# Clustered attention and two MLPs on one core: small attention tasks split into single instructions, and the one-hots' transposes moved within step 7

### What is the reference?

```python
def _attn_ref(q, k, v, centroids):          # B, H, S, D = 2, 8, 768, 64; 16 clusters a head
    ...
    q_assign = np.argmax(np.einsum('bhsd,hcd->bhsc', q_n, c_n), axis=-1)
    k_assign = np.argmax(np.einsum('bhsd,hcd->bhsc', k_n, c_n), axis=-1)
    mask = q_assign[:, :, :, None] == k_assign[:, :, None, :]
    scores = scale * np.matmul(q, k.transpose(0, 1, 3, 2))
    scores = np.where(mask, scores, -1000000000.0)
    scores = scores - np.max(scores, axis=-1, keepdims=True)
    attn = np.exp(scores)
    attn = attn / (np.sum(attn, axis=-1, keepdims=True) + 1e-09)
    return np.matmul(attn, v).astype(np.float32)
...
# then, on x = attention output as 1536 x 512:
#   softplus(x @ w_in) @ w_out, and a second MLP with a rational function
#   P(h) / Q(h) between its two products (512 -> 2048 -> 512, float32)
```

### What was edited?

Each of the small tasks that had two instructions in one step now has one in each of two steps: the maximum and the comparison of `find_cluster` (steps 1 and 2 where both were in step 2), the mask rows (steps 7 and 8), ScalarE's high halves of the context (2 and 3, 10 and 11 where they were in 3 and 9) and VectorE's low halves (both in step 4 as before, one before and one behind the copy; 10 and 11 where both were in 10). The weight pieces move from steps 2 and 8 to 1 and 9. VectorE makes the inverse directly after the guard in every step, and on even steps its small task now comes before its copy of the transposed tile. On TensorE the one-hots are transposed behind step 7's own transposes and not before them.

```diff
--- before.py
+++ after.py
@@ -363,8 +363,8 @@
                     set_centroids(g + 2)
                 if ahead and t == 4:
                     low_k(g + 1)
-                if t in (2, 8):
-                    low_of_piece(2 * g + t // 8, t // 8)
+                if t in (1, 9):
+                    low_of_piece(2 * g + t // 9, t // 9)
 
             set_centroids(0)
             low_k(0)
@@ -463,17 +463,16 @@
                 act.wait_ge(stage_loaded[slot], 16 * landed)
                 act.activation(win_hi[:, bass.ds(i * PIECE, PIECE)], stage[:, slot], ACT.Copy).then_inc(win_hi_done, 1)
 
-            def mask_rows(g):
+            def mask_rows(g, odd):
 
                 act.wait_ge(cl_turned, g + 1)
                 if not isinstance(g, int) or g > 0:
                     act.wait_ge(placed[0], PLACED * g)
                     act.wait_ge(placed[1], PLACED * g)
                 tokens = clT[:].rearrange("r (m o n) -> r m o n", o=2, n=P)
-                for odd in range(2):
-                    rows = slice(4 * C * odd, 4 * C * odd + 4 * C)
-                    act.activation(tokens[:, :, odd], bank_o[rows, 0, 0:HALF].rearrange("r (m n) -> r m n", n=P),
-                                   ACT.Identity, bias=mask_bias[rows], scale=mask_scale[rows]).then_inc(cl_masked, 1)
+                rows = slice(4 * C * odd, 4 * C * odd + 4 * C)
+                act.activation(tokens[:, :, odd], bank_o[rows, 0, 0:HALF].rearrange("r (m n) -> r m n", n=P),
+                               ACT.Identity, bias=mask_bias[rows], scale=mask_scale[rows]).then_inc(cl_masked, 1)
 
             def exps(g, t):
                 act.wait_ge(max_done, TILES * g + t + 1)
@@ -494,12 +493,11 @@
                                bank_t[:, 0, 0:HALF].rearrange("p (j q) -> p j q", q=P),
                                ACT.Copy).then_inc(turn_copied[0], 1)
 
-            def context_hi(g, h):
+            def context_hi(g, h, half):
                 act.wait_ge(pv_done, 2 * g + h + 1)
-                for half in range(2):
-                    to, at = out_row(h, 0), out_row(h, half)
-                    act.activation(x_hi[to:to + D, bass.ds(x_col(g, half), HALF)], bank_o[at:at + D, h, 0:HALF],
-                                   ACT.Copy).then_inc(ctx_hi, 1)
+                to, at = out_row(h, 0), out_row(h, half)
+                act.activation(x_hi[to:to + D, bass.ds(x_col(g, half), HALF)], bank_o[at:at + D, h, 0:HALF],
+                               ACT.Copy).then_inc(ctx_hi, 1)
 
             def att_step(g, t, first=False, ahead=True):
                 odd = t % 2 == 1
@@ -510,22 +508,23 @@
                     copy_turned(g, t - LAG)
                 if ahead and t == 0:
                     copy_scores(g + 1)
-                if t in (2, 8):
-                    high_piece(2 * g + t // 8, t // 8, g + 1)
-                if not first and t in (3, 9):
-                    context_hi(g - 1, t // 9)
+                if t in (1, 9):
+                    high_piece(2 * g + t // 9, t // 9, g + 1)
+                if not first and t in (2, 3, 10, 11):
+                    context_hi(g - 1, t // 10, t % 2)
                 if ahead and t == 4:
                     high_k(g + 1)
                 if ahead and t == 5:
                     high_q(g + 1)
-                if ahead and t == 7:
-                    mask_rows(g + 1)
+                if ahead and t in (7, 8):
+                    mask_rows(g + 1, t - 7)
 
             high_k(0)
             high_q(0)
             act.wait_ge(consts_made, 1)
             copy_scores(0)
-            mask_rows(0)
+            for odd in range(2):
+                mask_rows(0, odd)
             for t in range(TILES):
                 att_step(0, t, first=True)
             with act.Fori(1, PAIRS - 1) as g:
@@ -536,7 +535,8 @@
             for t in range(LAG):
                 copy_turned(PAIRS, t - LAG)
             for h in range(2):
-                context_hi(PAIRS - 1, h)
+                for half in range(2):
+                    context_hi(PAIRS - 1, h, half)
 
 
             def log_part(c, f):
@@ -672,16 +672,17 @@
                 if part == 0:
                     dve.wait_ge(cl_back, g + 1)
                     dve.tensor_reduce(cl_max[:], scores, AX_X, ALU.max).then_inc(cl_chain, 1)
+                if part == 1:
                     dve.wait_ge(cl_chain, 3 * g + 1)
                     dve.tensor_tensor(cl_is[:], scores, groups(cl_max[:]), ALU.is_equal).then_inc(cl_read, 1)
-                if part == 1:
+                if part == 2:
                     dve.wait_ge(cl_read, g + 1)
                     dve.tensor_tensor(cl_is[:], cl_is[:], rank[:].unsqueeze(1).broadcast_to([P, 4 * QT, C]),
                                       ALU.mult).then_inc(cl_chain, 1)
-                if part == 2:
+                if part == 3:
                     dve.wait_ge(cl_chain, 3 * g + 2)
                     dve.tensor_reduce(cl_first[:], cl_is[:], AX_X, ALU.max).then_inc(cl_chain, 1)
-                if part == 3:
+                if part == 4:
                     dve.wait_ge(cl_chain, 3 * g + 3)
                     if not isinstance(g, int) or g > 0:
                         dve.wait_ge(cl_turned, g)
@@ -712,13 +713,12 @@
                 dve.tensor_copy(probsT[:, h, QT // 2:QT, m * P:(m + 1) * P],
                                 bank_t[:, 1, 0:HALF].rearrange("p (j q) -> p j q", q=P)).then_inc(turn_copied[1], 1)
 
-            def context_lo(g, h):
-                for half in range(2):
-                    to, at = out_row(h, 0), out_row(h, half)
-                    cols = bass.ds(x_col(g, half), HALF)
-                    dve.wait_ge(ctx_hi, 4 * g + 2 * h + half + 1)
-                    dve.tensor_tensor(x_lo[to:to + D, cols], bank_o[at:at + D, h, 0:HALF],
-                                      x_hi[to:to + D, cols].bitcast(F32), ALU.subtract).then_inc(ctx_lo, 1)
+            def context_lo(g, h, half):
+                to, at = out_row(h, 0), out_row(h, half)
+                cols = bass.ds(x_col(g, half), HALF)
+                dve.wait_ge(ctx_hi, 4 * g + 2 * h + half + 1)
+                dve.tensor_tensor(x_lo[to:to + D, cols], bank_o[at:at + D, h, 0:HALF],
+                                  x_hi[to:to + D, cols].bitcast(F32), ALU.subtract).then_inc(ctx_lo, 1)
 
             def att_step(g, t, first=False, ahead=True):
                 late = not (first and t < 1)
@@ -726,28 +726,23 @@
                 row_max(g, t)
                 if late:
                     guard(g, t - 1)
+                    inverse(g, t - 1)
                 if odd and not (first and t < LAG):
                     copy_turned(g, t - LAG)
-                if late:
-                    inverse(g, t - 1)
+                if ahead and t in (1, 2, 3, 5, 6):
+                    find_cluster(g + 1, (1, 2, 3, 5, 6).index(t))
+                if not first and t in (4, 10, 11):
+                    context_lo(g - 1, t // 10, t % 2)
+                if ahead and t in (7, 8):
+                    low_q(g + 1, t - 7)
                 if not odd and not (first and t < LAG):
                     copy_turned(g, t - LAG)
-                if ahead and t == 2:
-                    find_cluster(g + 1, 0)
-                if ahead and t == 3:
-                    find_cluster(g + 1, 1)
-                if ahead and t == 5:
-                    find_cluster(g + 1, 2)
-                if ahead and t == 6:
-                    find_cluster(g + 1, 3)
-                if not first and t in (4, 10):
-                    context_lo(g - 1, t // 10)
-                if ahead and t in (7, 8):
-                    low_q(g + 1, t - 7)
+                if not first and t == 4:
+                    context_lo(g - 1, 0, 1)
 
             low_q(0, 0)
             low_q(0, 1)
-            for part in range(4):
+            for part in range(5):
                 find_cluster(0, part)
             for t in range(TILES):
                 att_step(0, t, first=True)
@@ -761,7 +756,8 @@
             for t in range(LAG):
                 copy_turned(PAIRS, t - LAG)
             for h in range(2):
-                context_lo(PAIRS - 1, h)
+                for half in range(2):
+                    context_lo(PAIRS - 1, h, half)
 
             def split_g(s, f, g):
 
@@ -967,10 +963,10 @@
                     cluster_scores(g + 1)
                 if ahead and t == 1:
                     turn_scores(g + 1)
+                if not (first and t < LAG) and t - LAG < (TILES if scoring else 0):
+                    turn(g, t - LAG)
                 if ahead and t == 7:
                     turn_clusters(g + 1)
-                if not (first and t < LAG) and t - LAG < (TILES if scoring else 0):
-                    turn(g, t - LAG)
 
             cluster_scores(0)
             turn_scores(0)
```

### Where does the old version spend its time?

The page is one execution under the profiler, slowest core; times in us unless marked ns, Lnnn a source line. Parts: engine busy times, 40 slices in busy tenths (PEclk is TensorE's granted clock), DMA queues, the critical chain, the costliest instruction groups (busy, mean ns, idle before and its releaser), DMA issues.

```text
span 816.7 us, 13537 instructions
## 1 busy us (share of the span) xinstructions
PE 773.3 (95%) x4337; PEld 667.9 (82%) x4337; DVE 554.4 (68%) x1055; ACT 491.6 (60%) x973; POOL 335.7 (41%) x352
## 2 busy tenths in 40 slices
PE   2898998998999999999999999989999999999997
PEld 1666665665666899999999999989998998999996
DVE  3768878878877663433343355567888888888885
ACT  2667777777776433433343343356777777777774
POOL 2536546545554690000000036655444444445443
PEclk9999999999999999999999999999999999999999
DMA  5665565565551240000000024410001001000001
GB/s 151 147 153 122 135 161 130 127 161 139 117 124 62 65 116 1 2 1 1 0 0 0 0 89 121 124 53 1 1 1 40 0 1 39 0 0 21 17 0 39
DMA packets 24465, 50.26 MB, mean 62 GB/s; under 512 B 3952, under 2 KB 6000, under 8 KB 24432
## 3 DMA queue, kind: packets, MB, share of 16 engines
q1 hardware_dynamic: 24432, 49.86, 23.8%
HBM read 26.25 MB, written 3.15 MB: 36 GB/s over the span
## 4 chain that ended last, share of the span: by engine, by line
PE 64%; DVE 15%; ACT 9%; issue 7%; DMA 2%; POOL 2%; DVEq 0%; ACTq 0%; SPq 0%; POOLq 0%
PE bank_s L1053 23%; PE bank_t L1010 12%; PE bank_o L1010 12%; PE bank_t L934 6%; PE bank_o L952 5%; DVE el_q L849 5%; PE bank_s L921 4%; DVE el_q L842 2%; DVE neg_max L692 2%; DVE el_p L845 2%; ACT el_r L605 2%; ACT el_r L607 2%; DMA q_op<-q_hi 2%; ACT probs L482 1%; ACT clT L475 1%
## 5 line engine op out<-in xcount | busy, mean ns | idle before, releaser
L341 POOL TENSOR_SCALAR probs<-probs,row_inv 128x768 f32<-128x768 f32 x96 | 92.6, 965 | 128.6 <-DVE row_inv L705 128.6
L482 ACT ACTIVATE probs<-bank_s,neg_max 128x768 f32<-128x768 f32 x96 | 86.5, 901 | 38.4 <-DVE neg_max L692 37.9
L934 PEld LDWEIGHTS bank_t<-ident,probs 128*128 128x128 f32 x576 | 63.9, 142 | 48.0 <-issue 28.8
L692 DVE TENSOR_REDUCE neg_max<-bank_s 128x1 f32<-128x768 f32 x96 | 91.3, 951 | 13.9 <-PE bank_s L921 12.3
L387 POOL TENSOR_TENSOR win_lo<-stage,win_hi 128x512 fp32r<-128x512 f32 x16 | 21.3, 1330 | 191.7 <-DVE win_hi L799 191.7
L921 PE MATMUL bank_s<-k_op,q_op 80*128 80x384 f32 (+1 forms) x384 | 94.8, 370 | 4.7 <-DMA k_op<-clT 4.2
L934 PE MATMUL bank_t<-ident,probs 128*128 128x128 f32 x576 | 83.6, 282 | 12.9 <-ACT probsT L493 12.2
L407 POOL TENSOR_TENSOR el_q<-el_a,el_v 128x384 f32<-128x384 f32 x64 | 66.7, 1042 | 69.1 <-ACT el_v L586 69.1
L413 POOL TENSOR_TENSOR g_lo<-el_q,g_hi 128x384 fp32r<-128x384 f32 x64 | 65.3, 1021 | 62.0 <-ACT g_hi L596 62.0
L1010 PE MATMUL bank_o<-x_hi,win_lo 128*128 (+1 forms) x256 | 86.1, 336 | 0.0
L1010 PE MATMUL bank_t<-x_hi,win_lo 128*128 (+1 forms) x256 | 86.1, 336 | 0.0
(11 more groups left out here) (110 smaller groups left out, 1722.0 us busy)
## 6 DMA issues: line engine op xcount, KB each, us to landing
stage<-in_w SPq DMA_DIRECT2D x32, 256.0 KB, 3.1
stage<-in_m SPq DMA_DIRECT2D x32, 256.0 KB, 2.7
k_op<-k_hi SPq DMA_DIRECT2D x32, 192.0 KB, 3.2
q_op<-q_hi SPq DMA_DIRECT2D x16, 384.0 KB, 4.5
raw_q<-in_qT SPq DMA_DIRECT2D x8, 384.0 KB, 3.3
raw_k<-in_kT SPq DMA_DIRECT2D x8, 384.0 KB, 3.8
k_op<-k_lo SPq DMA_DIRECT2D x16, 192.0 KB, 4.8
q_op<-q_lo SPq DMA_DIRECT2D x16, 192.0 KB, 4.8
```

What stands on the lines that cost most here:

```text
L341: pool.tensor_scalar(probs[:, t % 4], probs[:, t % 4], row_inv[:, t % 4:t % 4 + 1], 1.0, ALU.mult, ALU.mult).then_inc(normed, 1)
L482: act.activation(probs[:, t % 4].rearrange("p (i n) -> p i n", i=2), bank_s[:, 2 * (t % 2):2 * (t % 2) + 2, 0:HALF], ACT.Exp, bias=neg_max ...
L692: dve.tensor_reduce(neg_max[:, t % 4:t % 4 + 1], bank_s[:, 2 * (t % 2):2 * (t % 2) + 2, 0:HALF], mybir.AxisListType.XY, ALU.max, negate=Tr ...
L934: last = pe.transpose(bank_t[:, i, j * P:(j + 1) * P], probs[:, t % 4, k:k + P], ident[:])
```

### How long did it take before?

| | |
|---|---|
| median of 3 runs | 818.71 us (817.6 to 819.44) |
| profiled execution | 818.47 us, span 816.7 us |
| TensorE matmul busy | 773.3 us (95%) |
| VectorE busy | 554.4 us (68%) |
| ScalarE busy | 491.6 us (60%) |
| GpSimd busy | 335.7 us (41%) |

### What happened to the run time?

The edit cost 1.2% of the run time.

| | before | changed |
|---|---|---|
| median of 5 runs each | 819.44 us (817.6 to 820.46) | 828.32 us (827.45 to 828.58) |
| ratio to before | | 1.0121, 95% interval 1.0107 to 1.0135 |
| profiled span | 816.7 us | 826.8 us |
| one pair of heads, cluster scores to cluster scores | 30.43 us | 32.28 us |

The change makes the kernel 1.2% slower; the ratio is an estimate over all runs and not the quotient of the two medians (1.0108). All of it lies in attention: the first MLP's first product starts at 269.84 us before and at 279.58 us after, 9.7 us later, and what follows takes 546.9 and 547.2 us.

The account below looks back on a forecast made before the run. Attention was taken as bound in turn by TensorE and VectorE. A loss of 2.3 us less a gain of 0.7 gave 1.6 us for six pairs, about 9 us, taken as 8: likeliest 827 us, range 815 to 832.

Parts of the forecast that it names:

- The chain at steps 10 and 11: Attention, steps 10 and 11: context low halves wait for ScalarE's high halves, delaying transposes and cluster scores; 2.3 us a pair lost.
- stalls of 1.0 us at the transposes: Step 10: the second transposes wait for VectorE's transposed copy, now behind the low half; about 1.0 us of TensorE idle.
- 0.6 at the cluster scores: Step 11: VectorE's low half ends near 174.4, where the next cluster scores could start at 173.8; 0.6 us.
- 0.7 behind ScalarE's copy of these: After step 11: the late row maximum delays ScalarE's copy of the next cluster scores; another 0.7 us.
- the gains: Attention: one-hots behind step 7's transposes and a cluster instruction before VectorE's copy save time; 0.7 us a pair by step 10.
- The sum, 1.6 us a pair: Attention: 2.3 us lost minus 0.7 gained, for six pairs, less in the last; about 9 us, taken as 8.
- The MLP stages do not change: The MLP stages: claimed to stay as they were, with no change.

### Why was the prediction right, and where it missed?

The change made the kernel 1.2% slower (ratio 1.0121), 828.3 us against 819.4, and 827 had been forecast. The main cause is that ScalarE's high halves of head 1's context and VectorE's low halves, which read them, now fall in the same step. With only the high halves moved a step earlier the kernel took 816.0 us, ratio 0.9964 to the kernel before against 1.0121 for the whole change: 1.6 points. A pair then took 30.45 us, against 32.28 with the whole change and 30.43 before, so this alone takes off the whole loss of a pair; a smaller second cost, from VectorE's inverse made ahead of its copy, is then balanced by the change's gains: with the inverse back behind the copy alone the ratio fell from 1.0121 to 1.0065, 0.6 points.

- **The chain at steps 10 and 11 was forecast at 2.3 us a pair: mechanism right, size a little high.** Forecast were stalls of 1.0 us at the transposes, 0.6 at the cluster scores and 0.7 behind ScalarE's copy of these. The first two were 0.74 and 0.81 us; the third was 0.42 (from the cluster scores to their transposes 2.44 us before, 2.86 after). From step 10's scores to the next pair's step 2, a pair takes 10.17 us before and 11.89 after: 1.72 us.

  With this one part put into the kernel before, and nothing else, the kernel took 826.8 us (ratio 1.008, 1.0042 to 1.0117), and a pair 31.68.
- **Of the gains 0.7 us a pair were forecast to reach step 10: wrong, none did.** From step 2's scores to step 10's, TensorE took 20.26 us before and 20.37 after. The gain is there in the parts: with nothing changed but the one-hots' transposes, moved behind step 7's own, the kernel took 814.6 us and 0.56 us a pair less. The step that failed took for granted that VectorE's instructions keep their lengths when moved, and that the inverse can go ahead of the copy for nothing. With the inverse made ahead of the copy, GpSimd's scaling starts before VectorE's multiplication, which rose from 0.54 to 1.03 us in the mean; q's low halves rose from 0.58 to 0.77 and the comparison for the one-hots, which now starts earlier within GpSimd's 1.83 us subtraction, from 0.83 to 1.06. Summed over a pair that is 0.49 + 2 x 0.19 + 0.23 = 1.1 us on VectorE. The wait that the one-hots had caused at step 7 (0.78 us) became a wait for ScalarE's copy at the same step (1.00 us), as the row maxima came late.

  The trace shows the pattern behind it: started at 154.79 beside a scaling that ran from 154.48 to 155.39, the multiplication ended at 155.79; where VectorE started first it was GpSimd that took longer, 1.15 and not 0.91 us. The Trainium skill, SBUF — State Buffer, section "Who interferes with whom", says that a VectorE instruction with two inputs in SBUF contends with a GpSimd instruction that reads SBUF, and that issue order decides which of the two blocks. The trace agrees: the one that starts second is the longer in both orders.

  The experiments show the price of the inverse's place. The changed kernel with the inverse behind the copy on odd steps alone came to 824.3 us, ratio 1.0065 against 1.0121; with the high halves early as well, 812.0 us, ratio 0.9909 against 0.9964. There a pair took 29.69 us against 30.43 before: 0.74 us of gain, the size that had been forecast, once the chain and the inverse's place were out of the way.
- **The sum, 1.6 us a pair, fits partly by luck.** Measured were 1.85 us a pair (30.43 to 32.28). The loss was sized 0.6 us too high and the gain 0.8 too high, and the two errors nearly cancel. The step from there to the time was lucky as well: the sum gave about 9 us and 8 were taken without a reason, while in the profiled executions five pairs lost 8.9 us, the rest of attention behind them 2.95, and the first pair, which the forecast left as it was, gained 2.3, from a cause that no run shows.
- **The MLP stages do not change: right.** They take 546.9 us before and 547.2 after.

How the last half per cent divides was not tested by a run of its own: putting the inverse back behind the copy shortens two of VectorE's instructions a pair (the multiplication and the first low half of q), lets its copy start earlier on odd steps, lengthens the comparison to 1.63 us and delays GpSimd's scaling, all at once. The timelines give a reading, which is no test. From step 3's row maximum to the next, VectorE takes 2.55 us with the inverse ahead and 1.92 with it behind; 0.46 of the 0.63 us is the shorter multiplication, and the rest its earlier start. From step 2's scores to step 10's TensorE takes 20.37 and 19.54 us.

### What carries over to other kernels?

When a task is handed from one engine to another and split on both sides, keep the reader a step behind the writer: here writer and reader in the same step cost 1.8 us a pair, because the reader's wait stood in front of work that other engines needed. In the timeline, ask of each moved instruction when its input is ready, not only how long it is. And look at what runs on GpSimd beside each moved VectorE instruction: the same half-microsecond instruction took 0.54 or 1.0 us by which of the two engines started first.

### What did the runs show of the hardware?

- A VectorE multiplication of 128x384 floats, both inputs in SBUF, took 0.54 us when started before a GpSimd scaling of 128x768, and 1.00 us when started 0.3 us behind it. It ended 0.40 us after the scaling did.
- The comparison with two SBUF inputs took 0.83 us beside the last part of GpSimd's 1.8 us subtraction, 1.15 us when started 1.1 us into it, and 1.62 us when started 0.6 us into it. In one pair of each of the three kernels it ended 0.4 us after the subtraction.
- In the other order, with GpSimd's scaling started 0.2 us behind the multiplication, the multiplication kept its 0.54 us and the scaling took 1.15 us, not 0.91.
- VectorE's reads from PSUM beside the same GpSimd work kept their lengths: the row maximum 0.951 us and the copy 0.554 us in the mean, before and after. A row maximum at 152.38 us, beside a scaling from 152.10 to 153.25, took 0.95 us.
